# Attention, dense MLP and routed experts in one kernel: the low parts of u on VectorE, and the work on the sink values re-placed in three queues

## The edit

The low parts of blocks 5 and 6 are made by VectorE, between halves of `take_probsT` and `mask_scores`, with one semaphore for all blocks. In groups with `tb.i == 1`, `own_v_sinks` stands at the head of GpSimd's queue for the group instead of behind `carry_keys(tb)`; ScalarE's `take_v_sinks` stands before two of the logits instead of behind them, and VectorE's stands after the low part of block 4 instead of before the masks of tb. The remaining moves exchange neighbours: logits on ScalarE, exponentials, parts of the fold, splits of w2 at the start, and splits of an expert's w2 at the end. SyncE's queue is unchanged.

```diff
 GpSimd
-            def mlp_uT(g, k):
-                pool.wait_ge(uT_hi_done, 8 * g + k + 1)
-                pool.tensor_tensor(uT_w[:, 1, k, :], ab[:, k % 2, :], uT_w[:, 0, k, :].bitcast(F32), ALU.subtract).then_inc(uT_lo_pool, 1)
             def next_tile(t):
                 if t.i + 1 < QB:
                     carry_keys(t)
-                if t.i == 1:
-                    own_v_sinks(t.b)
             for g in range(GROUPS - 1):
                 ta, tb, tc = (group_tile(g + 1, j) for j in range(GT))
+                if tb.i == 1:
+                    own_v_sinks(tb.b)
                 next_tile(ta)
                 if g > 0:
                     for e in range(4):
                         product(g - 1, e, 2)
                 normalise(ta, 0)
...
                 normalise(tb, 1)
-                mlp_uT(g, 5)
                 next_tile(tc)
-                mlp_uT(g, 6)
...
 TensorE
-                        pe.wait_ge(uT_lo_ve, lo_by_vector(g, last_chunk))
-                        pe.wait_ge(uT_lo_pool, lo_by_pool(g, last_chunk))
+                        pe.wait_ge(uT_lo_done, 8 * g + last_chunk + 1)
...
 ScalarE
             fold_parts(0)
             exps(t[0], 0)
-            exps(t[0], 1)
             fold_parts(1)
             take_w3T(3)
+            exps(t[0], 1)
...
                 if g > 0:
                     logit(g - 1, 0, 2)
+                mlp_a(g, 0)
+                if g > 0:
                     logit(g - 1, 1, 2)
-                mlp_a(g, 0)
                 exps(ta, 0)
...
                     logit(g - 1, 5, 1)
+                    logit(g - 1, 5, 2)
                 scale_q(tb)
                 if g > 0:
-                    logit(g - 1, 5, 2)
+                    logit(g - 1, 6, 0)
                 mlp_uT(g, 2)
                 mlp_a(g, 3)
                 take_x(ta)
-                if g > 0:
-                    for j in range(GT):
-                        logit(g - 1, 6, j)
                 if tb.i == 1 and tb.b > 0:
                     take_v_sinks(tb.b)
+                if g > 0:
+                    logit(g - 1, 6, 1)
+                    logit(g - 1, 6, 2)
                 mlp_uT(g, 3)
...
 VectorE
                 sum_x(ta)
-                if tb.i == 1:
-                    take_v_sinks(tb.b)
                 mask_scores(tb, 0)
                 mlp_u(g, 3)
                 mlp_uT(g, 3)
                 mask_scores(tb, 1)
                 sums(tb, 0)
                 mlp_u(g, 4)
+                sums(tb, 1)
                 if g > 0:
                     route_choice(g - 1)
-                sums(tb, 1)
                 mlp_uT(g, 4)
+                if tb.i == 1:
+                    take_v_sinks(tb.b)
                 turn_q(tc)
                 mlp_u(g, 5)
                 if g > 0:
                     take_rank(g - 1)
                 take_probsT(tb, 0)
+                mlp_uT(g, 5)
                 take_probsT(tb, 1)
                 turn_k(tc)
                 mlp_u(g, 6)
                 if g > 0:
                     route_place(g - 1)
                 mask_scores(tc, 0)
+                mlp_uT(g, 6)
                 mask_scores(tc, 1)
...
             unit_h(0, 2, 2)
             take_rank(g)
             route_place(g)
+            unit_w2(0, 1, 2)
             unit_h(0, 2, 3)
...
-            unit_w2(0, 1, 2)
+            unit_w2(0, 1, KD - 1)
             unit_h(0, 2, 4)
-            unit_w2(0, 1, KD - 1)
```

More of the change, by code:

```diff
@@ L251, in build @@
         w3T_full, w3T_hi, w3T_lo = map(sem, ("w3T_full", "w3T_hi", "w3T_lo"))
-        uT_hi_done, uT_lo_ve, uT_lo_pool = map(sem, ("uT_hi_done", "uT_lo_ve", "uT_lo_pool"))
+        uT_hi_done, uT_lo_done = map(sem, ("uT_hi_done", "uT_lo_done"))
         x2_full, x2_taken = sem("x2_full"), sem("x2_taken")
@@ L332, in vector_no @@
             return len(by_vector) * g + by_vector.index((e, j))
[L334 to L341, removed]
         BY_PE = GT + 1
@@ L1611, in mlp_a @@
                 if 8 * g + k >= 2:
[L1612 to L1616, removed]
+                    act.wait_ge(uT_lo_done, 8 * g + k - 1)
                 copy(ab[:, k % 2, :], acc_a[:, 0:GN]).then_inc(a_taken, 1)
@@ L1726, in _ @@
             w2_part(1)
+            w2_part(2)
             mlp_x(t[2])
-            w2_part(2)
             fold_parts(7)
@@ L2172, in mlp_uT @@
                 ve.wait_ge(uT_hi_done, 8 * g + k + 1)
-                ve.tensor_tensor(uT_w[:, 1, k, :], ab[:, k % 2, :], uT_w[:, 0, k, :].bitcast(F32), ALU.subtract).then_inc(uT_lo_ve, 1)
+                ve.tensor_tensor(uT_w[:, 1, k, :], ab[:, k % 2, :], uT_w[:, 0, k, :].bitcast(F32), ALU.subtract).then_inc(uT_lo_done, 1)
             def logit(g, e, j):
@@ L2326, in _ @@
             mask_scores(t[0], 1)
+            fold_parts(1)
             sums(t[0], 0)
+            take_w3T(3)
             sums(t[0], 1)
-            fold_parts(1)
-            take_w3T(3)
             take_probsT(t[0], 0)
@@ L2445, in _ @@
                 mlp_u(g, k)
-                if k not in POOL_LO:
-                    mlp_uT(g, k)
+                mlp_uT(g, k)
                 if k == 1:
```

## The program it belongs to

```python
scores = where(is_sink | in_window, q @ k.T / sqrt(D), -1e9)     # q, k, v: (4, 8, 768, 64), 4 sinks, window 128
a = exp(scores - max); a = a / (sum(a) + 1e-9)
x = (a @ v)                                                      # -> 3072 tokens x 512
a, b = x @ w1, x @ w2                                            # 512 x 1024 each
x = (a * b @ w3) @ w_out                                         # u = a * b; w3 @ w_out is folded first
logits = x @ w_gate + modality_bias[modality_id]                 # 8 experts, the best one is taken
e = argmax(logits); gate = softmax(logits)[e]
out = gate * (relu(x @ ew1[e]) @ ew2[e])
```

## Baseline

| | |
|---|---|
| time, median of 3 | 896.42 us (894.73 to 896.85) |
| the profiled execution | 895.96 us, its span 894.3 us |
| TensorE matmul busy | 862.1 us (96%) |
| VectorE busy | 650.6 us (73%) |
| ScalarE busy | 448.9 us (50%) |
| GpSimd busy | 363.6 us (41%) |
| q_nat loads (64 KB), issue to landing | median 2.3 us |
| GpSimd low parts, L999 | 16 of 1013 ns |
| VectorE low parts, L2173 | near 0.56 us each |

### Its profile

How to read it: one execution, slowest core, us unless ns; L and a number is a source line. 1 busy time by engine, 2 the same in 40 slices (tenths; PEclk the granted TensorE clock), 3 DMA queues, 4 the chain that set the end, 5 groups by cost and what they waited for, 6 DMA issues and landing times.

```text
span 894.3 us, 21529 instructions
## 1 busy us (share of the span) xinstructions
PE 862.1 (96%) x7340; PEld 777.8 (87%) x7340; DVE 650.6 (73%) x1427; ACT 448.9 (50%) x1135; POOL 363.6 (41%) x433
## 2 busy tenths in 40 slices
PE   7999999899999899999899999999999999999996
PEld 6788998798998798998898997988899999999994
DVE  6676768676887686888676885436977777777774
ACT  3445445544645545654635645534155555555555
POOL 2441247547647647747736836521110000000001
PEclk9999999999999989999989999999999999999999
DMA  8654734224134223143224241242582111611111
GB/s 231 194 162 151 236 97 116 83 79 121 61 105 125 90 80 113 55 119 114 86 80 122 58 133 37 60 166 82 144 262 57 47 47 51 230 47 47 47 48 36
DMA packets 100935, 94.38 MB, mean 106 GB/s; under 512 B 52078, under 2 KB 75120, under 8 KB 100848
## 3 DMA queue, kind: packets, MB, share of 16 engines
q1 hardware_dynamic: 95648, 79.33, 30.2%
q0 software_dynamic: 4192, 13.66, 4.1%
q10 hardware_dynamic: 1008, 0.27, 0.1%
HBM read 67.73 MB, written 25.58 MB: 104 GB/s over the span
## 4 chain that ended last, share of the span: by engine, by line
PE 55%; DVE 15%; issue 9%; POOL 7%; ACT 6%; SPq 3%; DMA 3%; POOLq 0%; DVEq 0%; ACTq 0%
PE acc_b L374 4%; PE acc_b L376 4%; PE acc_b L375 3%; PE acc_a L374 3%; PE acc_a L375 3%; PE acc_a L376 3%; ACT scores L1565 3%; PE misc L368 3%; PE misc L370 3%; PE misc L369 3%; PE attn L368 2%; PE attn L370 2%; PE attn L369 2%; DVE scores L2102 2%; POOL product_a L994 2%
## 5 line engine op out<-in xcount | busy, mean ns | idle before, releaser
L942 POOL TENSOR_TENSOR scores<-scores,row_inv 128x256 f32<-128x256 f32 x96 | 66.9, 717 | 122.5 <-DVE row_inv L2116 122.5
L1064 POOL DMA_INDIRECT out<-row_out,ids_i x24 | 25.4, 1057 | 220.2 <-DVE row_out L2296 210.3
L374 PE MATMUL acc_b<-xT_w,w 128*128 128x384 f32 x256 | 90.4, 353 | 12.6 <-DVE ab L2168 11.6
L1539 ACT ACTIVATE ew<-raw_e 128x1024 fp32r (+1 forms) x92 | 93.4, 1051 | 12.9 <-issue 10.9
L374 PE MATMUL acc_a<-xT_w,w 128*128 128x384 f32 x256 | 89.8, 351 | 1.1 <-issue 0.6
L376 PE MATMUL acc_b<-xT_w,w 128*128 128x384 f32 x256 | 88.4, 345 | 0.0
L375 PE MATMUL acc_b<-xT_w,w 128*128 128x384 f32 x256 | 88.4, 345 | 0.0
L375 PE MATMUL acc_a<-xT_w,w 128*128 128x384 f32 x256 | 87.0, 340 | 0.0
L376 PE MATMUL acc_a<-xT_w,w 128*128 128x384 f32 x256 | 86.9, 339 | 0.0
L1565 ACT ACTIVATE scores<-scores,neg_max 128x132 f32<-128x132 f32 x192 | 75.1, 394 | 18.0 <-DVE neg_max L2106 18.0
L994 POOL TENSOR_TENSOR product_a<-row_out,gate_rows 128x512 f32<-128x512 f32 x42 | 55.3, 1317 | 46.8 <-ACT row_out L1539 35.7
(11 more groups left out here) (407 smaller groups left out, 2976.5 us busy)
## 6 DMA issues: line engine op xcount, KB each, us to landing
raw_e<-in_moe_w SPq DMA_DIRECT2D x24, 512.0 KB, 8.2
raw<-in_moe_w SPq DMA_DIRECT2D x16, 512.0 KB, 5.9
gate_rows<-gate_T SPq DMA_DIRECT2D x30, 256.0 KB, 4.2
v_nat<-in_v SPq DMA_DIRECT2D x24, 256.0 KB, 3.0
x_mid<-x_out SPq DMA_DIRECT2D x24, 256.0 KB, 2.1
x_in<-x_mid SPq DMA_DIRECT2D x24, 256.0 KB, 2.7
x_in<-routed SPq DMA_DIRECT2D x96, 64.0 KB, 2.0
q_nat<-in_q SPq DMA_DIRECT2D x80, 64.0 KB, 2.3
```

What stands on the lines that cost most here:

```text
L374: pe.matmul(o, w_hi, x_hi, start=start, stop=False, skip_group_check=True)
L942: pool.tensor_tensor(p, p, row_inv[:, at].unsqueeze(2).broadcast_to([P, 4, HALF]), ALU.mult).then_inc(probs_normal, 1)
L1539: return act.activation(o, i, ACT.Copy)
```

## Timing with the edit

New time over old: 1.0061, so slower.

The changed kernel takes 900.73 us (median of 5 runs, 900.3 to 900.8) against 895.92 us (5 runs): ratio 1.0061, 95% interval 1.0042 to 1.0079. The profiled execution has a span of 898.6 us, 4.3 us longer than before, with TensorE busy for 860.2 us.

The account below looks back on a forecast made before the run. The prediction took TensorE to set the end: 896.4 us, less 21 removed, plus 28 added, less 0.5 for the exchanges at start and end, gave 903 us, range 895 to 909, with a chance of 0.80 for slower.

Parts of the forecast that it names:

- What is removed: Group waits of TensorE for VectorE's u, three, 11.6 us, with low clock near 3.1 us each: about 21 us go.
- What is added: Three groups' TensorE waits behind ScalarE's copy of acc_a, the mask's data being late: 6.7, 6.6 and 5.4, 18.7 us.
- the group worked out: The group where GpSimd arrives at 419.94: mask data complete near 426.8, first product ends at 431.4, TensorE waits 6.7 us.
- The low clock behind the new waits: Lower TensorE clock after each of the three added waits: 9.3 us, making 28 us added with the waits.
- The low parts cost VectorE 9 us where it has slack: Blocks 5 and 6 on VectorE: 16 x 0.56 = 9 us in its slack; GpSimd's relief is off the path.
- The exchanges at start and end: Exchanges of neighbouring steps at the kernel's start and end: counted at 0 to -1 us.
- The other side: Pieces there in time, or late mask hidden from TensorE: only the removal is left, about 876 us; chance of faster 0.13.

## Looking back

### Why the prediction was right, and where its terms were off

The forecast was 903 us, slower; measured were 900.7 us against 895.9, slower by 0.6%. The main cause is the one that it named: the mask of the sink values was put at the head of GpSimd's queue, 5 to 7 us before its data had landed. GpSimd stood there for 18.3 us in three groups, ScalarE's copy of `acc_a` stood behind GpSimd's first product, and TensorE waited 14.3 us for that copy. With the mask alone put back in its old place, the changed kernel took 882.9 us (ratio 0.987); with the mask alone moved to the head, the old kernel took 908.8 us (1.016).

Five of the kernels measured form a chain from the old kernel to the changed one, in which each differs from the one ahead by one part of the change. The ratios are to the old kernel (near 895 us); each step is known to some 2 to 3 us.

| part of the change, added to the row above | time, us | ratio | step, us |
|---|---|---|---|
| ScalarE's and VectorE's sink steps later | 885.6 | 0.9898 | -9 |
| exchanges of logits, and those at start and end | 877.0 | 0.9802 | -9 |
| low parts of blocks 5 and 6 on VectorE | 879.9 | 0.9834 | +3 |
| choice of the experts behind the second sums | 882.9 | 0.9867 | +3 |
| mask at the head of GpSimd's queue | 900.7 | 1.0061 | +17 |

- *What is removed: three waits of 11.6 us, and the low clock behind them, 21 us in all.* Right for the waits, too large for the time. None of these waits is left in the changed kernel, and with a granted clock of 0.79 in each of three stretches of 16 us they make 11.6 + 10.1 = 21.7 us (the forecast took 3.1 us of clock per wait from 8 us at 0.59, which are 3.3). But all of the change except the mask's place brought only some 12 us: in that kernel TensorE waits 6.2 us for the choice of the experts and 2.1 for the sink probabilities, where the old kernel had none and 0.2. The sink steps moved alone brought 9 us.
- *What is added: 18.7 us of waits.* Right in kind and place, too large: 14.3 us. In the group worked out GpSimd's copies of keys took 0.61 and 0.39 us behind the wait, where 1.07 and 0.85 us were counted from the old trace, and its product 1.26 instead of 1.73. In the old trace VectorE ran instructions with two operands in SBUF beside them; in the new one it stood idle. The mask also began 1.4 us after the last piece was issued, where 2.0 were estimated.
- *The low clock behind the new waits: 9.3 us.* Too large: 6.9 us, with 0.79 in one stretch of 16 us and 0.89 in two. So waits and low clock came to 21.2 us, not 28. Even these are not all added time, since 3.3 us of the waits for the choice of the experts go when the head's waits come (6.2 to 2.9 us): the mask's place alone costs 17 us.
- *The low parts cost VectorE 9 us where it has slack.* This step failed: they were put at nothing and cost near 3 us of the kernel's time, 877.0 us against 879.9. Moved alone, they made the old kernel slower by 0.23%.
- *The choice of the experts behind the second sums.* The sum has no term for this exchange. It costs another 3 us, 879.9 against 882.9.
- *The exchanges at start and end: 0 to -1 us; those of the logits not counted.* Too small: together they bring 9 us. Between the two kernels that differ in them alone, group 0, which has no logits, is shorter by 2.1 us, and groups 1, 3 and 5 by near 2 us each. One of them also eased the harm of the head: with both logits ahead of ScalarE's copy, the head cost TensorE 17.6 us of waits, with one 14.3, in kernels that differ in other steps too.
- *The other side, 876 us, if the wait for the data is hidden.* Near: 882.9 with the mask put back, and 877.0 with the low parts and the choice put back as well. But data in time is not enough at every place. With the loads early and the mask at the head the kernel took 890.3 us, and with the mask behind the normalisations, where the data has long landed, 897.8 us, because of what the last section tells.

So the direction rests on the mechanism, the mask ahead of its data. That the time came within 2.3 us is in part luck: the forecast had 28 us added, less 21 removed; the chain has 17 us for the mask's place, less 12 for all the rest. Both terms were too large, and the errors nearly cancel.

What stays open: where in the small waits the cost of the low parts lies, and which of the exchanges of logits bring the gain.

### What to carry to other kernels

Before a step is moved forward in an in-order queue, find in the trace when its inputs land, and what else stands behind it in that queue; here one step moved 23 us ahead (from 443.08 to 419.94 in the old trace) cost more than all the rest of the change had won. A change of many parts is then best measured part by part: here the mask's place, the low parts and the order of the choice cost time, while the later sink steps and the exchanges of logits and of steps at the start gained near 1% each. Where VectorE and GpSimd both work in SBUF, look for single instructions of several times their usual length after every change of order, since a small shift can bring one about: here a mask of 1.5 us put ahead of GpSimd's products did.

### What the runs showed of the hardware

A VectorE instruction that reads two operands in SBUF can stand through a whole series of GpSimd instructions, not only through one. With the mask behind the normalisations, a subtraction of 128x384 (0.56 us by the median) took 4.98 us and ended 0.42 us after the last of the four GpSimd products that ran beside it. With the mask at the head and the loads early, a multiply with sum of 128x512 (0.7 to 1.6 us) took 6.46 us, over two copies and four products, and ended 0.55 us after the last. Where one more wait made GpSimd pause for 0.50 us, the same subtraction took 1.44 us and the kernel went from 897.8 to 883.3 us; the same cure at the other place, for the other instruction, brought 890.3 to 883.5 us.

The Trainium skill says in "SBUF — State Buffer", section "Who interferes with whom", that VectorE with two SBUF inputs contends with GpSimd's reads and that the one that comes second fully blocks. The runs agree that it blocks, and show more: the blocked VectorE instruction did not get its turn at the next GpSimd instruction's start (4.98 us over four products). At other times it did, as in the kernel before, where the same subtraction ended 0.41 us after the first of two such products:

```profile
433.69 1.43 DVE L2173 TENSOR_TENSOR uT_w<-ab,uT_w 128x384 fp32r<-128x384 f32 x1
...
433.17 1.54 POOL L994 TENSOR_TENSOR padding<-row_out,gate_rows 128x512 f32<-128x512 f32 x1
434.67 1.61 POOL L994 TENSOR_TENSOR product_a<-row_third,gate_rows 128x512 f32<-128x512 f32 x1
```

What decides that at such a seam wasn't found. That two operands in SBUF are the condition was not tested by a run of its own.

The length of the low clock behind a wait of TensorE does not follow the length of the wait closely: waits of 3.7 to 4.0 us in the old kernel each cost 3.4 us at the lower level, waits of 4.2 and 4.4 us in the changed one 1.8 us, and one of 5.8 us again 3.4.
